# Two weight chunks split ahead of the feed-forward part, and the last two pairs of x split by ScalarE and VectorE

### What is the reference?

```python
mask = q_bucket[:, :, :, None] == k_bucket[:, :, None, :]      # 6 hash bits, 16 heads of 768 x 64
scores = np.where(mask, scale * np.matmul(q, k.transpose(0, 1, 3, 2)), -1e9)
attn = np.exp(scores - np.max(scores, axis=-1, keepdims=True))
x = np.matmul(attn / (np.sum(attn, axis=-1, keepdims=True) + 1e-09), v)
x = x.transpose(0, 2, 1, 3).reshape(1536, 512)
x = np.maximum(np.maximum(x @ w1, x @ w2), x @ w3) @ w_out     # 512 -> 768 -> 512
h = x @ w_in                                                   # 512 -> 2048
g = np.where(h >= 1, h, np.where(h <= -1, 0.0, (h + 1) ** 2 / 4))
out = g @ w2_out                                               # 2048 -> 512
```

### Which lines change?

The loads of the first two weight chunks of batch 0 are issued ahead of the loads of the last two heads' values. Pool no longer splits pairs 6 and 7 of x; after its last normalisation it goes straight to the weight chunks. ScalarE rounds those two pairs to `x_high` (a new function, `round_out`), one ahead of the eviction of head 14 and one behind that of head 15, and VectorE subtracts to give `x_low`. The loop over the batches on SyncE is unrolled, so that the first two loads fall away in batch 0.

```diff
--- before.py
+++ after.py
@@ -292,11 +292,13 @@
         move_high(HEADS - 1, 1)
         move_bits(HEADS - 1, 1)
         for n in two:
+            sp.dma_start(ring_raw[n][:, 0:UP_COLS], w_up[n]).then_inc(ring_loaded[n], 16)
+        for n in two:
             sp.wait_ge(attended, HEADS - 3 + n)
             load_values(HEADS - 2 + n, n)
 
         sp.wait_ge(ring_low_ready, 2)
-        with sp.Fori(0, BATCH) as b:
+        for b in range(BATCH):
             def load_ring(source, c, at, n):
 
                 cols = source.shape[2]
@@ -308,7 +310,10 @@
                 sp.wait_ge(last_low_ready, FF_CHUNKS * b + c + 1)
                 sp.dma_start(out_raw[n][:, :], w_out[c]).then_inc(last_loaded[n], 16)
 
-            with sp.Fori(0, UP_CHUNKS - 1, 2) as c:
+            if b:
+                for n in two:
+                    load_ring(w_up, n, n, n)
+            with sp.Fori(2, UP_CHUNKS - 1, 2) as c:
                 for n in two:
                     load_ring(w_up, c + n, c + n, n)
             with sp.Fori(0, MID_CHUNKS - 1, 2) as c:
@@ -406,10 +411,6 @@
         slots(PAIRS - 1, 2, True)
         for s in range(LAG_NORM):
             normalise(PAIRS, s, False)
-        for s in (3, 5):
-            split_out(PAIRS, s)
-        for s in (3, 5):
-            split_out(PAIRS + 1, s)
 
         with pool.Fori(0, BATCH) as b:
             def cut_ring(c, at, cols, n):
@@ -521,13 +522,21 @@
         with act.Fori(2, PAIRS - 1) as pair:
             slots(pair, 2, False)
         slots(PAIRS - 1, 2, True)
+        def round_out(pair):
+            act.wait_ge(evicted, 4 * pair + 4)
+            high_of(x_high[:, pair, :], x_sum[:, :]).then_inc(x_high_ready, 1)
+
         for s in range(LAG_T):
             bring_first(PAIRS, s, 4)
             if s < 2:
                 evict(PAIRS, s, 2)
-        for s in (TILES, TILES + 1, 2 * TILES, 2 * TILES + 1):
+        for s in (TILES, TILES + 1):
+            if s == TILES:
+                round_out(PAIRS - 2)
             evict(PAIRS, s, 2)
-        act.wait_ge(x_low_ready, PAIRS + 2)
+        for s in (2 * TILES, 2 * TILES + 1):
+            evict(PAIRS, s, 2)
+        round_out(PAIRS - 1)
 
         with act.Fori(0, BATCH) as b:
             with act.Fori(0, UP_CHUNKS) as c:
@@ -695,7 +704,10 @@
         for j in two:
             nc.vector.memset(credit[:, 6:7], 0.0).then_inc(sums_free[j], 1)
             dve.wait_ge(sums_free[j], 1)
-        dve.wait_ge(x_low_ready, PAIRS + 2)
+        for pair in (PAIRS - 2, PAIRS - 1):
+            dve.wait_ge(x_high_ready, pair + 1)
+            nc.vector.tensor_tensor(x_low[:, pair, :], x_sum[:, :], x_high[:, pair, :].bitcast(F32),
+                                    ALU.subtract).then_inc(x_low_ready, 1)
         for j in two:
             nc.vector.memset(credit[:, 7:8], 0.0).then_inc(side_free[j], 1)
             dve.wait_ge(side_free[j], 1)
```

### What does the profiler show before the change?

The page is one execution under the profiler, slowest core; times in us unless marked ns, Lnnn a source line. Parts: engine busy times, 40 slices in busy tenths (PEclk is TensorE's granted clock), DMA queues, the critical chain, the costliest instruction groups (busy, mean ns, idle before and its releaser), DMA issues.

```text
span 765.4 us, 12422 instructions
## 1 busy us (share of the span) xinstructions
PE 734.2 (96%) x3988; PEld 629.6 (82%) x3988; DVE 440.4 (58%) x688; ACT 307.0 (40%) x602; POOL 397.9 (52%) x463
## 2 busy tenths in 40 slices
PE   6899999999999959999999999998999999999997
PEld 5766676667666549999988999887999998989996
DVE  6878888888888504443145555563444225555554
ACT  3566666676666501111133334332111124334333
POOL 4655867667767462432465454461434256454441
PEclk8999999999999979999999999999999999999999
DMA  4213222332221211111222112214111112221112
GB/s 154 65 56 104 88 64 66 83 106 64 66 70 27 93 49 75 41 41 35 76 64 75 55 55 75 89 51 156 41 62 27 47 56 82 69 68 55 56 40 82
DMA packets 22458, 52.17 MB, mean 68 GB/s; under 512 B 2740, under 2 KB 4916, under 8 KB 22440
## 3 DMA queue, kind: packets, MB, share of 16 engines
q1 hardware_dynamic: 20712, 48.80, 20.7%
q10 hardware_dynamic: 1728, 3.15, 1.1%
HBM read 45.29 MB, written 3.15 MB: 63 GB/s over the span
## 4 chain that ended last, share of the span: by engine, by line
PE 76%; DVE 11%; ACT 7%; issue 4%; POOL 1%; DMA 1%; DVEq 0%; POOLq 0%; SPq 0%; ACTq 0%
PE bank L850 15%; PE bank L851 15%; PE bank L852 15%; PE bank L791 10%; PE bank L778 8%; PE bank L806 6%; DVE work_c L734 6%; PE bank L809 4%; DVE work_a L731 3%; ACT work_a L554 2%; ACT g_high L460 2%; ACT work_b L552 1%; PE bank L763 1%; PE bank L766 1%; PE bank L764 1%
## 5 line engine op out<-in xcount | busy, mean ns | idle before, releaser
L329 POOL TENSOR_TENSOR gate_cell<-identity 1x1 f32<-1x1 f32 x139 | 26.8, 193 | 337.2 <-PE bank L852 251.2
L734 DVE TENSOR_TENSOR work_c<-work_a,work_b 128x384 f32<-128x384 f32 x64 | 82.5, 1290 | 73.8 <-ACT work_a L554 73.8
L658 DVE TENSOR_REDUCE minus_max<-bank 128x1 f32<-128x768 f32 x96 | 91.8, 957 | 35.6 <-PE bank L809 33.3
L850 PE MATMUL bank<-x_high,ring_high 128*128 x288 | 97.6, 339 | 9.3 <-POOL ring_low L423 9.3
L483 ACT ACTIVATE weights<-bank,minus_max 128x768 f32<-128x768 f32 x96 | 86.5, 901 | 44.4 <-DVE minus_max L658 44.0
L369 POOL TENSOR_SCALAR weights<-weights,row_inv,row_uniform 128x768 f32<-128x768 f32 x96 | 104.1, 1089 | 0.0
L423 POOL TENSOR_TENSOR ring_low<-ring_raw,ring_high 128x512 fp32r<-128x512 f32 (+2 forms) x52 | 98.9, 1901 | 4.3
L852 PE MATMUL bank<-x_high,ring_low 128*128 x288 | 97.3, 338 | 0.0
L851 PE MATMUL bank<-x_low,ring_high 128*128 x288 | 97.3, 338 | 0.0
L850 PE MATMUL bank<-y_high,ring_high 128*128 128x384 f32 x256 | 86.9, 339 | 2.0 <-ACT work_b L552 2.0
L852 PE MATMUL bank<-y_high,ring_low 128*128 128x384 f32 x256 | 86.7, 339 | 0.0
(11 more groups left out here) (107 smaller groups left out, 1401.8 us busy)
## 6 DMA issues: line engine op xcount, KB each, us to landing
ring_raw<-w_up SPq DMA_DIRECT2D x12, 768.0 KB, 4.5
ring_raw<-w_in SPq DMA_DIRECT2D x32, 256.0 KB, 2.7
out_raw<-w_out SPq DMA_DIRECT2D x32, 256.0 KB, 2.6
q_raw<-q_t SPq DMA_DIRECT2D x16, 384.0 KB, 3.4
k_raw<-k_t SPq DMA_DIRECT2D x16, 384.0 KB, 4.0
v_raw<-v_r SPq DMA_DIRECT2D x16, 192.0 KB, 2.4
ring_raw<-w_mid SPq DMA_DIRECT2D x8, 384.0 KB, 3.0
out<-staged ACTq DMA_DIRECT2D x12, 256.0 KB, 2.5
```

The lines of the kernel that those rows point to most:

```text
L658: nc.vector.tensor_reduce(minus_max[:, s:s + 1], bank[:, 2 * (i % 2):2 * (i % 2) + 2, 0:HALF], AX.XY, ALU.max, negate=True).then_inc(max_r ...
L734: nc.vector.tensor_tensor(work_c[:, j, :], work_a[:, j, :], work_b[:, j, :], ALU.add).then_inc(g_ready, 1)
L850: mm(out, w_pair[0], x_pair[0], start=start, stop=False)
```

### How long did it take before?

| what | value |
|---|---|
| median of 3 runs | 765.5 us (763.78 to 766.11) |
| profiled execution, its own time | 767.23 us |
| its span | 765.4 us |
| mean granted TensorE clock | 0.982 |
| PE busy | 734.2 us, 96% |
| DVE / ACT / POOL busy | 440.4 / 307.0 / 397.9 us |
| chain that ended last, shares | PE 76%, DVE 11%, ACT 7%, issue 4%, POOL 1% |
| load of one w_up chunk, 768 KB, issue to landing | 4.5 us |

### What did the forecast say?

Where the change acts, the prediction took the kernel as bound by a chain that leaves TensorE to wait for Pool. Gains of 9.31 + 2.84 - 0.30 = 11.85 us took 765.5 to 753.7 us, range 752.0 to 755.8.

### What happened to the run time?

The edit saved 1.5% of the run time.

| | before | after |
|---|---|---|
| median | 765.81 us (763.78 to 766.36) | 754.06 us (752.61 to 755.46) |
| ratio | | 0.9851 (0.9822 to 0.9881) |
| span of the profiled execution | 765.4 us | 751.2 us |
| end of the attention on TensorE | 271.08 us | 269.54 us |
| first feed-forward matmul | 280.39 us | 269.54 us |

A forecast was written before the change was run, and what follows sets the result against it.

The forecast's parts named there:

- the gap: At the seam, TensorE idles 9.31 us while Pool splits pair 7 of x before the weights; the whole gap closes.
- the slow stretch behind it: Behind the gap, 20 matmuls take 6.20 us at granted clock 0.51 instead of 3.36, costing another 2.84 us.
- the entry into the loop: At the start of the feed-forward loop, 0.30 us of issue remains and is taken off the gain.
- The clock: Behind the seam, the clock should stay at its full level, having had no idle stretch, winning back 2.84 us.
- Two chunks in time: At the seam, Pool has the first weight chunk ready near 266.7 us, the second near 271.9, both in time for TensorE.
- The other side: Two weight loads ahead of the last heads' values stall the attention by 9 us: 768.3 us; chance of slower 0.01.

### Why was the prediction right?

**The main cause.** At the seam from the attention to the feed-forward part, TensorE stood for 9.31 us in the kernel before, because Pool split the last pair of x before the first weight chunk, and only the weight chunk was wanted at once: the first batch reads pairs 0 to 3 of x, and the last two pairs only come up in the second batch. Four lines of the kernel before show it, TensorE's wait and Pool's timeline:

```profile
PE bank L850 <- POOL ring_low L423: 9.3, 1, 9.3
```

```profile
272.18 0.18 POOL L329 TENSOR_TENSOR gate_cell<-identity 1x1 f32<-1x1 f32 x1 [7.75 <-ACT x_sum L496]
272.31 0.81 POOL L379 CAST x_high<-x_sum 128x768 fp32r<-128x768 f32 x1
273.20 1.80 POOL L382 TENSOR_TENSOR x_low<-x_sum,x_high 128x768 fp32r<-128x768 f32 x1
```

The last pair is only whole when the attention has ended at 271.08 us and ScalarE has moved it out of PSUM. Pool stood idle for 7.75 us until then, with the chunk's split queued behind. With the chunk first, TensorE goes from its last attention matmul to its first feed-forward matmul with no wait, and the kernel takes 754.06 instead of 765.81 us, ratio 0.9851 (0.9822 to 0.9881). That Pool's order is the cause is shown, against 766.25 us for the kernel before in those runs: with one chunk split ahead of x, and all of x still on Pool, the kernel took 754.67 us (ratio 0.9840); with x moved to ScalarE and VectorE as in the change, but Pool made to wait for it, it took 764.57 us (ratio 0.9983).

**The sum.** The prediction took 9.31 us for the gap, 2.84 us for the slow stretch behind it and 0.30 us back for the entry into the loop: 11.85 us, 753.7 us. Measured were 11.75 us. No term failed in its mechanism; the smallest was a little off, for the first matmul stands right behind the last of the attention, and the entry shows only in its own 0.38 us against 0.17 to 0.18 of the ones behind it. That sum and medians meet within 0.1 us is luck: the ratio's interval leaves some 9 to 14 us, and the two terms stand on their own rows.

**The clock.** The prediction read the 20 matmuls at a granted clock of 0.51, the 1.2 GHz level, as a consequence of the idle time before them. With 52 matmuls on zeros in the gap of the kernel before, the same stretch ran 36 matmuls at 1.00, the 2.4 GHz level, and the kernel took 763.29 us against 766.25, ratio 0.9962 (0.9943 to 0.9980). So of the gain about 9 us are the gap and about 3 us the clock; by the interval of that ratio the clock's part is 1.5 to 4.4 us, and by the rows 2.84. The Trainium skill says in "TensorE: Matmul & The Clock Gate", Part 1, What's actually happening, that the throttled state is the default and that activity releases it; these two runs agree in this: the clock was at the lower level behind idle time and at the full one where TensorE had been kept busy.

**Two chunks in time.** The prediction said that the first chunk would be ready over 4 us before TensorE leaves the attention. It was, by 4.3 us (265.21 against 269.54 us), and Pool then waited 11.37 us for TensorE before the third chunk. The second chunk, forecast for 271.9, was whole at 271.04, while TensorE was at the first until about 282.0 (72 matmuls in 12.46 us).

**The other side.** The prediction's way to a slower kernel was that the two weight loads, now ahead of the values of the last two heads, would starve the attention. They didn't: from 254 us to the end of the attention the chain holds only TensorE. Nor were the early loads needed: with them put back the kernel took 753.64 us, though Pool then waited 1.06 us for the load and its margin fell to 3.25 us (267.60 against 270.85).

**What the move of x bought.** Nothing that shows beside the order: 754.06 us with it, 754.67 without, with overlapping intervals. It takes 5.2 us of splits off Pool (0.81 + 1.82 + 0.81 + 1.80), but Pool had that time, since it waits for TensorE in either case (11.37 and 2.60 us). On the other side it adds a wait: ScalarE waited 2.13 us for VectorE's split of pair 6 before it moved head 14 out of PSUM. That was done at 268.80 us, 0.74 us before the attention ended, and cost nothing.

**A trap in the traces.** The two profiled executions differ by 14.2 us, more than the medians. The difference is made of 9.31 us of the gap, 3.35 us behind it (the clock, and some tenths in later waits), and 1.54 us before the seam, where the attention ended earlier. That last part isn't the change's. In the six traces the attention ended between 269.08 and 272.40 us, latest in the kernel that only exchanges Pool's order at the seam, and all of that spread is there by 60 us: the 78th of VectorE's row maxima, counted back from the last, starts between 55.64 and 59.01 us, and from it to the end of the attention each trace takes 213.2 to 213.4 us.

A second such part lies at the border between the two batches, where TensorE also waits, in every trace. In the kernel before, after the change, and with Pool made to wait, the granted clock in the 6.20 us behind that border was 0.72 to 0.74, a mix of the two levels, and 23 or 24 matmuls ran; in the other three kernels it was 1.00, the 2.4 GHz level, and 33 ran. From the border to the end it was 243.2 to 243.5 us in the former and 241.7 to 241.9 in the latter. These 1.5 us or so are in both profiled executions of the comparison, so they cancel there. Why only some traces show them is open: in the 8 us ahead of the border TensorE was busy for 3.40 us before, 3.42 after the change and 3.41 with the filled gap, and behind it the clock was 0.72, 0.72 and 1.00.

### What carries over to other kernels?

Where two phases meet, list what the next phase's first instruction truly reads and put that first on the engine that prepares it; work that is only wanted a batch later goes behind, and moving it to another engine may be needless. Price an idle stretch of TensorE at its length plus what the lower clock behind it costs, here 9.3 + 2.8 us; read both from the chain and the stretch behind the gap. To tell a cause from what was changed along with it, run the order alone and the move alone: here the one gave the whole gain and the other at most 0.4%.

### What did the runs show of the hardware beyond that?

VectorE's subtraction of two tensors in SBUF all but stands while Pool does the same kind of work. Two rows of the timeline after the change, Pool's and VectorE's:

```profile
284.12 3.50 POOL L424 TENSOR_TENSOR ring_low<-ring_raw,ring_high 128x1536 fp32r<-128x1536 f32 x1
```

```profile
284.77 3.27 DVE L727 TENSOR_TENSOR h_low<-work_c,h_high 128x384 f32 x1 [0.81 <-ACT h_high L461]
```

The same instruction takes 0.56 us where Pool is idle, and beside Pool it ends only 0.42 us behind Pool's. The kernel before has such instructions of 3.27 us too. With one of the two operands in PSUM (`bank`) VectorE wasn't slowed, as the kernel with Pool's order alone shows; the first row is Pool's, the other two VectorE's:

```profile
279.13 3.51 POOL L418 TENSOR_TENSOR ring_low<-ring_raw,ring_high 128x1536 fp32r<-128x1536 f32 x1
```

```profile
279.40 0.56 DVE L710 TENSOR_TENSOR work_b<-bank,work_a 128x384 f32<-128x384 f32 x1 [1.62 <-ACT work_a L538]
281.37 1.69 DVE L717 TENSOR_TENSOR h_low<-work_c,h_high 128x384 f32 x1 [0.82 <-ACT h_high L462]
```

The one with `bank` took its 0.56 us in the midst of Pool's 3.51; the one with both operands in SBUF took 1.69 us and ended, again, 0.42 us behind Pool's.

At the seam of the kernel after the change, the split of pair 6 of x took VectorE 1.93 us, beside Pool's rounding of a chunk and the start of its subtraction, which itself took 4.05 instead of 3.45 us; the split of pair 7 took 0.96 us with Pool at rest. The Trainium skill says in "GPSIMD Engine Reference", Key points, that the two engines share their SBUF interfaces and contend when a VectorE instruction has two SBUF inputs; the trace agrees. At this seam it cost nothing, because neither result was wanted yet.

The start of the kernel differs from trace to trace. The granted clock from 12 to 45 us, before any code that the change touches, in the kernel before:

```profile
12.00:20.00 8.00, 5.25 (x18) 3.72 (x16) 5.32 (x7) 3.10 (x6) 1.87 (x1) 0.70 0.16 46
...
30.00:45.00 15.00, 13.13 (x73) 10.44 (x72) 11.64 (x23) 9.03 (x19) 10.70 (x12) 0.87 0.24 71
```

and in the kernel after:

```profile
12.00:20.00 8.00, 5.79 (x19) 4.84 (x20) 5.30 (x7) 3.60 (x7) 1.86 (x1) 0.64 0.17 47
...
30.00:45.00 15.00, 12.58 (x77) 9.66 (x76) 13.49 (x25) 9.88 (x21) 10.79 (x12) 1.00 0.28 78
```

From 12 to 20 us it was between 0.50 and 0.95 in the six traces, and from 30 to 45 us between 0.84 and 1.00. That can be only a part of the 3.3 us between the earliest and the latest end of the attention. In the kernel with the filled gap these clocks were 0.93 and 1.00, and its attention ended at 271.66 us, later than in the kernel before with 0.70 and 0.87 (271.08). What else differs wasn't tested.
